# Order of the token chunks of layer 1: the narrow chunk first instead of last

**Trace summary.** One profiled execution on the slowest core, in us unless ns is written; L12 is line 12 of the kernel. 1 busy time (PEld: TensorE's weight loads), 2 busy tenths in 40 slices (PEclk: granted clock), 3 DMA queues, 4 the chain that ended last, 5 costly groups with the idle time before them and its releaser, 6 DMA issues.

```text
span 1157.9 us, 21473 instructions
## 1 busy us (share of the span) xinstructions
PE 1128.1 (97%) x7776; PEld 1038.6 (90%) x7776; DVE 645.3 (56%) x1436; ACT 554.9 (48%) x1009; POOL 506.0 (44%) x416
## 2 busy tenths in 40 slices
PE   7999999999998999999999999999999999999998
PEld 6999999999998898888888888988888989898987
DVE  5998998998886336436436333373452453443321
ACT  5777777777775325334334334452342332332232
POOL 3765766667786335435425435222212222221221
PEclk9999999999998999999999999999999999999999
DMA  3354464465356776766766774896456555554352
GB/s 111 102 180 139 131 191 141 133 191 181 119 170 246 273 265 245 270 250 245 280 246 238 270 255 157 313 340 247 153 203 228 184 188 211 191 211 168 131 199 75
DMA packets 86869, 233.50 MB, mean 202 GB/s; under 512 B 10240, under 2 KB 18432, under 8 KB 84736
## 3 DMA queue, kind: packets, MB, share of 16 engines
q1 hardware_dynamic: 86784, 232.37, 57.9%
HBM read 184.63 MB, written 47.71 MB: 201 GB/s over the span
## 4 chain that ended last, share of the span: by engine, by line
PE 87%; DVE 7%; issue 2%; DMA 1%; ACT 1%; POOL 0%; SPq 0%; DVEq 0%; ACTq 0%; POOLq 0%
PE h_ps L708 26%; PE y_ps L759 17%; PE y_ps L755 16%; PE turned L673 10%; PE turned L642 7%; PE scores L663 6%; DVE probs L1052 5%; PE h_ps L732 4%; DVE x_ops L1136 1%; DMA q_raw<-qT_dram 1%; DVE probs L1037 1%; DMA wout_raw<-w_out_dram 0%; POOL g_lo L621 0%; ACT expo L855 0%; DVE wout_lo L1148 0%
## 5 line engine op out<-in xcount | busy, mean ns | idle before, releaser
L621 POOL TENSOR_TENSOR g_lo<-g,g_hi 128x512 fp32r<-128x512 f32 (+1 forms) x160 | 186.6, 1187 | 510.8 <-ACT g_hi L960 510.8
L708 PEld LDWEIGHTS h_ps<-x_ops,slot 128*128 128x128 f32 x2688 | 340.7, 192 | 15.4 <-DVE x_ops L1136 2.0
L708 PE MATMUL h_ps<-x_ops,slot 128*128 128x256 f32 x2688 | 345.1, 284 | 2.9 <-DVE g L1122 1.4
L673 PE MATMUL turned<-v_nat,probsT 128*128 128x65 f32 (+1 forms) x1440 | 181.3, 274 | 0.0
L673 PEld LDWEIGHTS turned<-v_nat,probsT 128*128 128x128 f32 x1440 | 175.5, 195 | 0.5
L1052 DVE SCALAR_TENSOR_TENSOR probs<-probs,thresh,expo 128x576 f32<-128x576 f32 x144 | 161.8, 1123 | 5.5 <-ACT expo L855 4.4
L855 ACT ACTIVATE expo<-probs,neg_max 128x576 f32<-128x576 f32 x144 | 111.2, 772 | 77.9 <-DVE probs L1052 74.3
L1037 DVE TENSOR_SCALAR_CACHE_REDUCE probs<-scores,consts 128x576 f32<-128x576 f32 x144 | 117.1, 813 | 33.8 <-PE scores L663 31.3
L642 PE MATMUL turned<-ident,probs 128*128 128x128 f32 x720 | 108.5, 282 | 13.1 <-DVE probs L1052 10.0
L755 PE MATMUL y_ps<-g_hi,wout_hi 128*128 128x512 f32 (+1 forms) x320 | 119.4, 373 | 0.7 <-POOL g_lo L621 0.7
L755 PE MATMUL y_ps<-g_hi,wout_lo 128*128 128x512 f32 (+1 forms) x320 | 119.2, 373 | 0.0
(11 more groups left out here) (82 smaller groups left out, 1584.0 us busy)
## 6 DMA issues: line engine op xcount, KB each, us to landing
slot<-ws SPq DMA_DIRECT2D x80, 1024.0 KB, 5.4
slot<-ws SPq DMA_DIRECT2D x64, 768.0 KB, 7.5
ws<-slot SPq DMA_DIRECT2D x16, 1024.0 KB, 5.9
ws<-prep SPq DMA_DIRECT2D x16, 1024.0 KB, 9.8
k_raw<-kT_dram SPq DMA_DIRECT2D x64, 144.0 KB, 2.9
w_block<-w_in_dram SPq DMA_DIRECT2D x32, 256.0 KB, 5.8
v_nat<-v_dram SPq DMA_DIRECT2D x32, 162.5 KB, 2.6
q_raw<-qT_dram SPq DMA_DIRECT2D x32, 144.0 KB, 3.2
```

The source lines that it names most:

```text
L621: pool.tensor_tensor(g_lo[:, q % 2, fi, 0:width], g[:, fi, 0:width], g_hi[:, q % 2, fi, 0:width].bitcast(F32), ALU.subtract).then_inc(g_lo ...
L673: last = pe.matmul(slot[:, BANK + OCOL:BANK + OCOL + width], probsT[:, side, j * P:(j + 1) * P], values(j), start=(j == 0), stop=(j == QB ...
L708: last = pe.matmul(h_ps[:, bank, 0:HALF_T], slot[:, q % 3, wp, a, kb * P:(kb + 1) * P], x_ops[:, b, xp, kb * HALF_T:(kb + 1) * HALF_T], st ...
```

**Starting point.**

| what | value |
|---|---|
| median of 3 runs | 1157.19 us (1153.59 to 1158.9) |
| the profiled execution | 1160.04 us, its span 1157.9 us |
| PE busy | 1128.1 us (97%) |
| DVE, ACT, POOL busy | 645.3, 554.9, 506.0 us |
| chain that ended last | PE 87%, DVE 7%, issue 2% |
| last matmul with v in attention ends | at about 375.0 us |
| first `contract` (y_ps) begins | at 386.12 us |
| layer 1's narrow chunk, its first matmul | at 714.6 us |
| longest PE wait from 700 to 790 us | h_ps L708 for DVE g L1122, 1.4 us |
| median of a mask (L1052) in 231 to 255 us | 819 ns |

**Reference program.**

```python
# attention: q, k, v are (4, 8, 576, 64), float32
scores = 0.125 * (q @ k.T)                  # per batch and head
thresh = max(scores, -1) - tau
p = softmax(where(scores >= thresh, scores, -1e9))
x = (p @ v) as 2304 tokens x 512
# layer 1: w_in 512 x 2048, w_out 2048 x 512
h = x @ w_in;  g = h * clip(h + 3, 0, 6) / 6;  x = g @ w_out
# layer 2: the same shapes
h = x @ w_in;  g = h - tanh(h);                out = g @ w_out
```

**Modification.** The chunk of 256 tokens, which layer 1 took last, is taken first (tokens 0 to 255), and the four wide ones follow at an offset of 256. Layer 2 keeps its order (four wide, then the narrow one). So the first chunk has two x operands, which are kept in places 5 and 6 of `x_ops`, and in attention POOL makes two splits and no sum, ACT two roundings. In the epilogue the first half of the narrow group's matmuls runs, then the last turn of the attention rows, then the second half; ACT copies the turned rows (`take_x`) after the two activations of that group. In a narrow group `between` of ACT, and with it the preparation of layer 2's weights, comes after the group's own work, in a wide one ahead of it; the preparation meets three narrow groups (q = 2, 4, 6) where it met one (q = 32). The second layer's w_out is loaded and split from q = 34 on as before, and most of those groups are now wide. The copies of y are cut to the width of the narrow chunk.

```diff
@@ -13,7 +13,7 @@
 STEPS = 9
 X_STEP = 4
 HI_STEPS = (3, 6)
-X_HI_STEPS = (1, 8)
+X_HI_STEP = 1
 PEELED = 5
 GROUPS = 8
 FULL = 4
@@ -184,8 +184,11 @@
             layer, c = divmod(chunk, CHUNKS)
             return layer, chunk, c, p
 
+        def wide(chunk):
+            return 0 < chunk < 2 * CHUNKS - 1
+
         def is_full(q):
-            return place(q)[2] < FULL
+            return wide(place(q)[1])
 
         def counted(per_group):
             out = [0]
@@ -214,7 +217,7 @@
         X_BASE, T_BASE, XDMA_BASE, YDMA_BASE, Y_BASE = [0], [0], [0], [0], [0]
         Y_BLOCKS = []
         for chunk in range(2 * CHUNKS):
-            full, layer = chunk % CHUNKS < FULL, chunk // CHUNKS
+            full, layer = wide(chunk), chunk // CHUNKS
             tokens = WIDE if full else HALF_T
             X_BASE.append(X_BASE[-1] + (7 if full else 2))
             T_BASE.append(T_BASE[-1] + (4 if full else 0))
@@ -224,8 +227,11 @@
         YD_BASE = [sum(n // 2 for n in Y_BLOCKS[:chunk]) for chunk in range(2 * CHUNKS + 1)]
 
         def chunk_tokens(chunk):
-            c = chunk % CHUNKS
-            return slice(WIDE * c, WIDE * c + (WIDE if c < FULL else HALF_T))
+            at = WIDE * (chunk % CHUNKS) - (HALF_T if 0 < chunk < CHUNKS else 0)
+            return slice(at, at + (WIDE if wide(chunk) else HALF_T))
+
+        def y_width(chunk):
+            return D if chunk >= CHUNKS or wide(chunk) else HALF_T
 
         def x_parts(chunk):
             at, parts = chunk_tokens(chunk), []
@@ -252,21 +258,21 @@
             return folded(t_sum[:, {T1: 0, T2: 1, T3: 2, T4: 3}[name], :])
 
         def x_source(chunk, n):
-            if chunk % CHUNKS == FULL:
+            if not wide(chunk):
                 return quarter(n, 0)
             return quarter(*QUARTER[n]) if n in QUARTER else t_of(n)
 
+        def x_at(chunk):
+            return T4 if chunk == 0 else 0
+
         def x_free(eng, chunk, n):
-            if chunk == 0:
-                return
-            q = GROUPS * chunk - 1
-            if is_full(q):
-                eng.wait_ge(h_ready, H_BASE[q] + n + 1)
-            else:
-                eng.wait_ge(h_ready, H_BASE[q + 1])
+            if chunk > 1:
+                eng.wait_ge(h_ready, H_BASE[GROUPS * chunk - 1] + n + 1)
+            elif chunk == 1 and n >= x_at(0):
+                eng.wait_ge(h_ready, H_BASE[GROUPS])
 
         def x_operands(chunk, early):
-            if chunk % CHUNKS == FULL:
+            if not wide(chunk):
                 return range(2) if early else ()
             return range(4) if early else range(4, 7)
 
@@ -399,7 +405,7 @@
                         sp.dma_start(x_raw[:, :, to], xs[KB * b:KB * (b + 1)].rearrange("k p s -> p k s")[:, :, src]
                                      ).then_inc(x_loaded, 16)
                 else:
-                    sp.wait_ge(y_stored, 16 * (chunk - CHUNKS + 1))
+                    sp.wait_ge(y_stored, 16 * min(CHUNKS, chunk - CHUNKS + 2))
                     sp.dma_start(x_raw[:, :, 0:tokens.stop - tokens.start], y1[:, :, tokens]).then_inc(x_loaded, 16)
 
             def load_block(layer, half):
@@ -430,7 +436,7 @@
                 else:
                     sp.wait_ge(a_stored, 16 * HALVES * (layer + 1))
                     sp.wait_ge(h_ready, H_BASE[q - 2])
-                if c < FULL:
+                if is_full(q):
                     sp.dma_start(slot[:, q % 3, :, 0:4, :].bitcast(F32), ws[layer][2 * p + 1]
                                  ).then_inc(slot_loaded[q % 3], 16)
                     sp.dma_start(slot[:, q % 3, :, 4:7, :].bitcast(F32), ws[layer][2 * p, :, :, 0:3, :]
@@ -560,20 +566,10 @@
             pool.wait_ge(q_ready, 1)
             q_lo(1, 1)
 
-            def sum_x(n):
-                t1, t2, t3, t4 = (t_of(name) for name in (T1, T2, T3, T4))
-                a, b, op = ((quarter(0, 1), quarter(0, 0), ALU.subtract), (quarter(1, 1), t1, ALU.subtract),
-                            (quarter(1, 1), quarter(0, 1), ALU.subtract), (quarter(1, 0), t2, ALU.subtract))[n]
-                if n == 0:
-                    pool.wait_ge(x_loaded, x_loaded_by(0))
-                else:
-                    pool.wait_ge(t_summed, n)
-                pool.tensor_tensor((t1, t2, t3, t4)[n], a, b, op).then_inc(t_summed, 1)
-
             def split_x(n):
                 pool.wait_ge(x_hi_done, n + 1)
-                pool.tensor_tensor(folded(x_ops[:, n, 1, :]), x_source(0, n),
-                                   folded(x_ops[:, n, 0, :]).bitcast(F32), ALU.subtract).then_inc(x_lo_done, 1)
+                pool.tensor_tensor(folded(x_ops[:, x_at(0) + n, 1, :]), x_source(0, n),
+                                   folded(x_ops[:, x_at(0) + n, 0, :]).bitcast(F32), ALU.subtract).then_inc(x_lo_done, 1)
 
             def split_half(half, raw, low, high, n):
                 at = slice(2 * n, 2 * n + 2)
@@ -605,11 +601,8 @@
                     q_lo(2 * i + 3, 1)
                     pool.wait_ge(q_ready, 2 * i + 4)
                 split_half(i, raw, lo, hi, 1)
-                if x_pair in (0, 1):
-                    sum_x(2 * x_pair)
-                    sum_x(2 * x_pair + 1)
-                for n in {2: (0, 1), 3: (2, 3), 4: (4, 5, 6)}.get(x_pair, ()):
-                    split_x(n)
+                if x_pair in (1, 2):
+                    split_x(x_pair - 1)
 
             pairs(pool, pair)
             normalize(PAIRS - 1, 1)
@@ -685,9 +678,6 @@
                     pe.wait_ge(summed, SUM_BASE[q] + U3)
                 elif k == 6:
                     pe.wait_ge(summed, SUM_BASE[q] + C22)
-                elif q == 0:
-                    if k == 0:
-                        pe.wait_ge(s_taken, UNITS * PAIRS)
                 elif not is_full(q - 1):
                     pe.wait_ge(g_ready, G_BASE[q - 1] if k in (0, 2) else G_BASE[q])
                 elif k == 0:
@@ -719,6 +709,8 @@
                         pe.wait_ge(x_lo_done, X_BASE[chunk + 1])
                 if p >= 2:
                     pe.wait_ge(g_ready, G_BASE[q - 2] + part + 1)
+                elif chunk == 0:
+                    pe.wait_ge(s_taken, UNITS * PAIRS)
                 elif p == 1:
                     pe.wait_ge(summed, SUM_BASE[q - 2] + (C12 if part == 0 else U2))
                 elif part == 0:
@@ -726,7 +718,8 @@
                 else:
                     pe.wait_ge(g_ready, G_BASE[q - 1] + 1)
                 bank = plain_bank(q, part)
-                passes = [(a, b, kb, wp, xp) for a, b in (((3, 0), (2, 1)) if part == 0 else ((0, 0), (1, 1)))
+                at = x_at(chunk)
+                passes = [(a, at + b, kb, wp, xp) for a, b in (((3, 0), (2, 1)) if part == 0 else ((0, 0), (1, 1)))
                           for kb in range(2) for wp, xp in ((0, 0), (0, 1), (1, 0))]
                 for n, (a, b, kb, wp, xp) in enumerate(passes):
                     last = pe.matmul(h_ps[:, bank, 0:HALF_T], slot[:, q % 3, wp, a, kb * P:(kb + 1) * P],
@@ -745,7 +738,7 @@
                     pe.wait_ge(w1_split, FB)
                 three = ((g_hi, wout_hi), (g_hi, wout_lo), (g_lo, wout_hi))
                 first, end = (p, part) == (0, 0), (p, part) == (GROUPS - 1, 1)
-                width = WIDE if c < FULL else HALF_T
+                width = WIDE if is_full(q) else HALF_T
                 for b in range(Y_BLOCKS[chunk]):
                     if first and chunk and b < Y_BLOCKS[chunk - 1]:
                         base = (YA_BASE, YD_BASE)[b % 2][chunk - 1]
@@ -818,13 +811,11 @@
             times_v(UNITS - 2, UNITS * PAIRS % 2, unit_slot((), -2))
             pe.wait_ge(probsT_ready, n)
             times_v(UNITS - 1, (UNITS * PAIRS - 1) % 2, EPILOGUE_UNIT)
-            for k in range(4):
-                product(0, k)
+            hidden(0, 0)
             pe.wait_ge(o_taken, n - 1)
             pe.wait_ge(o_normed, PAIRS)
             turn_o(1, EPILOGUE_ROWS)
-            for k in range(4, 7):
-                product(0, k)
+            hidden(0, 1)
 
             for q in range(1, TOTAL):
                 if is_full(q):
@@ -911,18 +902,16 @@
                     if w in HI_STEPS:
                         n = HI_STEPS.index(w)
                         round_half(i, par == 0, slot[:, 1 + par, 0, 0:4, :], n, 2)
-                    if w in X_HI_STEPS and isinstance(i, int):
-                        n = 2 * (i - (PAIRS - PEELED + 1)) + X_HI_STEPS.index(w) - 1
-                        if 0 <= n < 7:
-                            round_x(0, n)
+                    if w == X_HI_STEP and isinstance(i, int) and i - (PAIRS - PEELED) in (1, 2):
+                        round_x(0, i - (PAIRS - PEELED) - 1)
 
             def round_x(chunk, n):
-                if chunk % CHUNKS < FULL and n not in QUARTER:
+                if wide(chunk) and n not in QUARTER:
                     act.wait_ge(t_summed, T_BASE[chunk] + {T1: 1, T2: 2, T3: 3, T4: 4}[n])
                 else:
                     act.wait_ge(x_loaded, x_loaded_by(chunk))
```

(16 more changed lines are left out.)

**After the run.** Change in run time: -0.43%.

The changed kernel takes 1151.34 us (median of 20 runs, 1148.51 to 1155.35), the kernel before 1157.27 us (20 runs, 1153.59 to 1164.30). The ratio is 0.9957, with a 95% interval of 0.9945 to 0.9969: about 5.0 us faster; the two medians lie 5.9 us apart. What follows goes by the ratios, and turns them into us at 1157.3. The profiled execution has a span of 1149.5 us against 1157.9.

A forecast was written before the change was run, and what follows sets the result against it. The prediction took TensorE to bound the kernel nearly everywhere, and summed 1157.2 - 5.8 (gain in attention) + 4.5 (costs behind it) to about 1156 us. It named 1155.5 us, between 1149 and 1162.

The forecast's parts named there:

- a gain of 5.8 us in attention: Last five pairs of attention: side work removed from POOL and ACT gives back 2.8 + 3 = 5.8 us.
- a cost of 4.5 us behind it: Behind 375 us: slot 2 late by 1.5 us, preparation in groups 4 and 6 about 1.5 us each.
- the last pair with its fall of the clock: 351 to 375 us: 3.5 us of gaps, about 2.6 us of clock; half of these six expected back.
- 2.8 us for pairs 11 to 14: Four attention pairs: TensorE gets through 189 instructions in 24 us, against 193 as mean, losing about 2.8 us.
- splits on GpSimd lengthen the masks on VectorE: Last five pairs: side work lengthens masks TensorE waits for, 1.64 us beside a split against 0.82 in the loop.
- Slot 2: Behind attention: issued about 382.5 us, lands 5.4 us later, while TensorE wants it at about 386; costs 1.5 us.
- The preparation in groups 4 and 6: Narrow groups: preparation waits for a store landing after 9.8 us, low parts of g queue behind; about 1.5 us each.
- The other transitions: Remaining transitions between chunks: said only to move, with no cost counted.
- The way to the other side: Narrow groups with preparation stall 4 us each, clock falls, little won in attention: 1164 us; slower by over 0.5%: 0.20.

**Why the prediction was right in its direction and too small.**

The prediction was 1155.5 us, between 1149 and 1162, with a gain of 5.8 us in attention and a cost of 4.5 us behind it. Measured were 1151.3 us against 1157.3, a ratio of 0.9957 (0.9945 to 0.9969): inside the range, at 5.0 us where the prediction had 1.7 (its terms add up to 1.3). Most of the miss is the cost, which was 1.5 us in the traces; most of the rest is the last pair with its fall of the clock, put at 3 us and worth about 3.8 (3.6 by the clock, 0.2 without it). In what follows, pairs 11 to 15 are the last five pairs of heads in attention.

**The main cause is the side work that left attention's last five pairs**: the load of 256 of 512 tokens, four sums and five splits on GpSimd, five roundings on ScalarE. A kernel with the wide chunk still first, and only this work taken out (all its matmuls stay, but those of the first chunk read two operands in place of seven, so its values are left out), had a ratio of 0.9927 (0.9908 to 0.9946), the whole gain and more. The new order of the chunks gives back part of it. What the work cost came in two ways, and by the ratios the fall of TensorE's clock behind it was the larger one, though the intervals don't settle that:

- **The clock.** In the profiled execution before, TensorE waited 1.12 us and then 1.28 us in the last pair, with 0.77 us of transposes and a row of matmuls with v between, and the granted clock fell to 0.50 from 368.8 to 379.04 us. Matmuls without a use in those waits held it at 1.00, and the kernel before then ran at 0.9969 (0.9954 to 0.9984), 3.6 us faster (1.9 to 5.3); the changed kernel won nothing by the same fill (0.9957). By the two profiled executions the fall cost 3.2 us in pair 15 (32.56 us down to 29.32) and 1.7 us behind it (782.60 down to 780.86), 5.0 us together. The prediction took 2.6 us of clock and 3.5 us of gaps from the window of 351 to 375 us and expected half of these six back, about 3 us. This term was too small: from the kernel before to the changed one, pair 15 alone gave 3.9 us, and the part of the fall behind 375 us wasn't in the sum. The Trainium skill (TensorE: Matmul & The Clock Gate, "What's actually happening") says that a gate halves TensorE's clock by how busy it has been of late; the trace agrees with the two levels, 1.00 and 0.50. The runs tell how often it came. In the profiled executions a mean granted clock of 0.999 or 1.000 went with no fall ahead of the last 2 us, and falls of 6.8 and 10.24 us went with 0.997, 0.996 and 0.995. The runs with a mean under 0.999 are:

| kernel | runs under 0.999 |
|---|---|
| the kernel before (on two chips) | 44 of 46 |
| the changed kernel | 8 of 20 |
| changed, only the three splits of pair 15 put back, with their roundings | 7 of 7 |
| changed, only the earlier side work put back | 5 of 12 |
| changed, all side work put back | 11 of 11 |
| wide chunk first, side work taken out | 2 of 6 |
| kernel before, waits filled | 2 of 12 |
| changed, waits filled | 5 of 12 |

So the work in pair 15 brings a fall nearly every time, and without it one still comes in some runs, with the waits filled or not.

- **The pairs themselves.** The prediction had 2.8 us for pairs 11 to 14. They gave 2.1 us between the profiled executions before and after (90.53 and 88.43), and 3.0 us between the two kernels with their waits filled (91.29 and 88.29). The size held, in part by luck: it rested on a mean of 193 instructions of TensorE in 24 us, taken against 199, and the trace shows 191 before and 196 after (721 in 90.53 and in 88.43 us). Its reason didn't hold. It said that splits on GpSimd lengthen the masks on VectorE. VectorE's busy time in pairs 11 to 14 is 79.56 us before and 79.60 after: GpSimd's remaining work, such as the splits of weights, lengthens the same masks (1.80 us at the longest in both) with or without the x operands. Only the last pair has a mask less in conflict, 1.64 us down to 0.82. By the traces, about half of the 2.1 us was the 1 MB transfer of x (512 KB after the change), which stands in the queue ahead of q in pair 11. The median from issue to landing of those 144 KB transfers of q was 5.5 us and is 3.9, ScalarE waited 1.07 us for them, and the pair went from 23.1 to 21.95 us. The transfers of that stretch and ScalarE's wait, in the kernel before:

```profile
x_raw<-xs SPq DMA_DIRECT2D x1, 1024.0 KB, 8.6
q_raw<-qT_dram SPq DMA_DIRECT2D x2, 144.0 KB, 5.5
265.92 0.68 ACT L861 ACTIVATE qq<-q_raw 128x576 fp32r<-128x576 f32 x1 [1.07 <-DMA q_raw<-qT_dram]
```

  With load, sums and the earlier splits put back, ScalarE waited 2.13 us there and the pair took 24.2 us, so wait and pair both grew by 1.1 us. No run put the transfer back alone. The other three pairs took 22.5 us each and take 22.1, 21.9 and 22.4; no run told their second rounding on ScalarE (0.62 us) apart from the work on GpSimd.
- **The masks.** The Trainium skill (SBUF — State Buffer, "SBUF: two separate sides") says that VectorE with two SBUF inputs and GpSimd take a shared port in turns, each for a whole instruction. The masks of 0.82 us alone and 1.64 us beside a split agree with that, and so does a mask of 1.66 us where only the three splits of the last pair were put back.

**The cost was 1.5 us in the traces, and not 4.5**: behind attention the kernel before with its waits filled took 780.86 us, the changed kernel 782.37 (782.38 with its waits filled). This is the term that was mis-sized most. The times are less sure of it: the kernel with the wide chunk first and the side work out is 3.4 us ahead of the changed one by the ratios, with an uncertainty of 2.6. Three points:

- Slot 2 was said to come 1.5 us late. TensorE waited 1.3 us for it. That step was right. These are TensorE's waits from 366.85 to 425 us after the change (us in total, times, longest):

```profile
PE h_ps L698 <- DVE x_ops L1125: 1.6, 3, 0.7
PE h_ps L725 <- DMA slot<-ws: 1.3, 1, 1.3
PE turned L635 <- POOL o_raw L551: 0.7, 1, 0.7
PE y_ps L748 <- POOL g_lo L614: 0.5, 1, 0.5
```

- The preparation in groups 4 and 6 was to stall TensorE for 3 us in all, since a store takes 9.8 us to land. It cost at most the 0.5 us of the last line. The 9.8 us is the median of all 16 stores; the three of this stretch landed after 5.3 to 7.9 us, and ScalarE waited 0.3 us in total for one (view of the tile `prep` from 375 to 425 us; the first line's columns are ns from shortest to longest, the last line's us to landing):

```profile
L430 SPq DMA_DIRECT2D ws<-prep x3: 332/332/338, 386.0 to 409.3; - x3
...
  DMA ws<-prep: 0.3, 1
...
DMA to landing us min/median/max: 5.3/7.8/7.9
```

- The other transitions were said only to move. TensorE waited 1.6 us for x operands at the first wide chunk after the change, and before it 1.4 us for g where the narrow chunk met the wide ones (narrow to wide, ahead of layer 2). That step was right too.

The way to the other side that the prediction named, stalls of 4 us with the clock falling in them and 1164 us, didn't come: no stall of TensorE in the first chunk is over 1.3 us, and the clock is 1.00 from 367.11 us to the last matmul.

**What stays open.** The means of the granted clock tell that a run had a fall, and no trace tells at which place in the runs that were not profiled. In the profiled execution of the kernel with the wide chunk first and the side work out, the clock fell behind waits of 1.12 and 0.5 us, and in that of the changed kernel it stayed up behind waits of 1.12 and 0.45 us; what decides between the two is not shown. With only the three splits of pair 15 put back, the clock fell in all seven runs, and the ratio was still 0.9963, not apart from the 0.9957 of the change. So the split of the 5.0 us into 3.6 by the clock and 1.4 by the rest has an uncertainty of at least 1.7 us to either side.

**What to carry to other kernels.**

Side work that fits into idle time of its own engine isn't free where the pipeline runs thin. At the end of a stage, waits of TensorE that lie close together can bring its clock down as well, and here the fall cost more (3.6 us by the ratios) than those waits (1.12 and 1.28 us). Look at the granted clock in windows of a few us around each transition, and count what a fall costs in the stage behind it too. A transfer that is needed much later shouldn't stand in the queue ahead of one that is needed now, and a median of landing times over the whole kernel is no price for one stretch of it.

**What the runs showed that was not expected.**

At the end of attention the clock fell to 0.50 behind waits of TensorE of 1.12 and 1.28 us, with work between them, and once behind one of 0.5 us, with one of 1.1 us ahead of it. It stayed low for 10.24 us in the kernel before and in the one with the wide chunk first and the side work out, and for 6.8 us in the one with only the three splits of pair 15 put back, though TensorE was busy for most of that time (in the kernel before 5.79 of 6.49 us and 3.75 of 3.75). Of the same kernel, executions with and without a fall exist. And 23 matmuls without any use made a kernel faster, at a ratio of 0.9969 (0.9954 to 0.9984).
